# More constant products on TensorE between the router and the first expert slot

**Profiler page.** One profiled execution on the slowest core, in us unless ns is written; L12 is line 12 of the kernel. 1 busy time (PEld: TensorE's weight loads), 2 busy tenths in 40 slices (PEclk: granted clock), 3 DMA queues, 4 the chain that ended last, 5 costly groups with the idle time before them and its releaser, 6 DMA issues.

```text
span 935.9 us, 16792 instructions
## 1 busy us (share of the span) xinstructions
PE 913.9 (98%) x5593; PEld 803.3 (86%) x5594; DVE 462.0 (49%) x756; ACT 326.5 (35%) x765; POOL 288.6 (31%) x310
## 2 busy tenths in 40 slices
PE   9999995999999999999999999999999999999998
PEld 6888872888888888888799999999999999999997
DVE  5888868855517477573064332333333333333223
ACT  5666671444444444444332122112122112121111
POOL 2333353368668588865200000100010011001000
PEclk9999996999999999999999999999999999999999
DMA  7777773656346266354040000100010001000000
GB/s 170 181 182 178 223 263 95 232 181 213 122 148 224 79 224 214 123 164 161 23 136 1 23 23 1 46 12 11 23 34 11 22 25 42 0 0 23 12 1 34
DMA packets 94070, 90.77 MB, mean 97 GB/s; under 512 B 65712, under 2 KB 66160, under 8 KB 94032
## 3 DMA queue, kind: packets, MB, share of 16 engines
q1 hardware_dynamic: 82480, 63.75, 22.9%
q0 software_dynamic: 7808, 19.96, 6.5%
q10 hardware_dynamic: 3744, 6.58, 1.9%
HBM read 74.24 MB, written 16.02 MB: 96 GB/s over the span
## 4 chain that ended last, share of the span: by engine, by line
PE 96%; DVE 2%; ACT 1%; issue 0%; ACTq 0%; DVEq 0%
PE ps L1620 32%; PE ps L1638 16%; PE ps L1519 15%; PE ps L1538 15%; PE ps L1380 4%; PE ps L1358 3%; PE ps L1368 2%; PE ps L1550 2%; PE ps L1334 2%; PE ps L1492 1%; PE ps L1348 1%; PE ps L1436 1%; PE ps L1424 1%; PE ps L1322 1%; PE ps L1597 1%
## 5 line engine op out<-in xcount | busy, mean ns | idle before, releaser
L1620 PE MATMUL ps<-n_t,arena 128*128 (+1 forms) x1728 | 312.8, 335 | 0.0
L1620 PEld LDWEIGHTS ps<-n_t,arena 128*128 128x128 f32 x1728 | 303.4, 188 | 6.1
L1638 PE MATMUL ps<-arena,u_split 128*128 128x512 f32 x648 | 162.8, 395 | 0.9 <-DVE u_split L1257 0.9
L1519 PE MATMUL ps<-arena,x_t 128*128 x600 | 144.5, 397 | 1.0 <-ACT x_t L824 1.0
L1538 PE MATMUL ps<-arena,h_t 128*128 x600 | 143.3, 394 | 1.1 <-DVE h_t L1288 1.1
L1638 PEld LDWEIGHTS ps<-arena,u_split 128*128 128x128 f32 x648 | 119.5, 188 | 23.5 <-ACT u_split L927 1.3
L1519 PEld LDWEIGHTS ps<-arena,x_t 128*128 128x128 f32 x600 | 112.1, 190 | 23.9 <-issue 1.6
L1538 PEld LDWEIGHTS ps<-arena,h_t 128*128 128x128 f32 x600 | 111.0, 188 | 24.1 <-issue 1.5
L1250 DVE TENSOR_TENSOR act_u<-act_u,ps 128x384 f32<-128x384 f32 x72 | 39.8, 552 | 178.1 <-ACT act_u L916 178.1
L1050 DVE TENSOR_TENSOR arena<-stage,arena 128x2048 fp32r<-128x2048 f32 x39 | 117.8, 3020 | 1.3
L1047 DVE CAST arena<-stage 128x2048 fp32r<-128x2048 f32 x39 | 56.4, 1445 | 100.8 <-PE ps L1538 99.3
(11 more groups left out here) (191 smaller groups left out, 901.9 us busy)
## 6 DMA issues: line engine op xcount, KB each, us to landing
stage<-in_moe_w_dram SPq DMA_DIRECT2D x30, 1024.0 KB, 5.2
y_slots<-y_out ACTq DMA_DIRECT2D x25, 256.5 KB, 2.7
x_g<-x_rows SPq DMA_DIRECT2D x18, 256.0 KB, 5.1
v_local<-in_v_dram SPq DMA_DIRECT2D x24, 128.0 KB, 2.8
stage<-in_moe_w_gate_dram SPq DMA_DIRECT2D x3, 1024.0 KB, 5.1
stage<-in_moe_w_val_dram SPq DMA_DIRECT2D x3, 1024.0 KB, 5.0
stage<-in_moe_w_out_dram SPq DMA_DIRECT2D x3, 1024.0 KB, 5.3
qk_in<-in_q_dram SPq DMA_DIRECT2D x24, 96.0 KB
```

The source lines that it names most:

```text
L1519: last = mm_(ps[:, f, :], x_t[:, pa, cc, :], arena[:, bass.ds(off + col, 512)], start=cc == 0 and n == 0, stop=cc == KD - 1 and n == 2)
L1620: last = mm_(ps[:, 2 * n + j % 2, 0:MT], arena[:, col:col + P], rows, start=cc == 0 and i == 0, stop=cc == KD - 1 and i == 2)
L1638: last = mm_(ps[:, 4 + t, :], u_split[:, j % 2, pa, t * P:(t + 1) * P], arena[:, at + pb * CH:at + pb * CH + 512], start=j == 0 and i == 0 ...
```

**Starting point.**

- median of 3 runs: 937.23 us (935.58 to 937.64)
- profiled execution: 937.52 us, span 935.9 us
- TensorE busy: 913.9 us, 98% of the span
- VectorE / ScalarE / GpSimd busy: 49% / 35% / 31%
- granted TensorE clock, mean: 0.991 of full
- the chain that ended last: TensorE 96%, VectorE 2%, ScalarE 1%

**Task.**

```
attn = masked_softmax(q @ k.T / 8) @ v        # 4 x 8 heads, 576 x 64; local or strided mask
x = attn as (2304, 512)
logits = x @ w_gate;  e_idx = argmax(logits)  # 8 experts
gate_w = softmax(logits)[e_idx];  eom = sigmoid(x @ w_output_gate)[e_idx]
for e in range(8):                            # each token goes to one expert
    h = relu(x[e_idx == e] @ w1[e])           # 512 -> 1024
    out[e_idx == e] = gate_w * eom * (h @ w2[e])
x = out
xn = x / rms(x) * rms_g
g = xn @ w_gate2;  out = (silu(g) * (xn @ w_val)) @ w_out    # 512 -> 1536 -> 512
```

**Patch.**

`spin` is called in three new places and with other counts in the old ones: 9 times before the wait for the experts (`hot_ready`), 27 times behind the two counting products, twice ahead of the second and third batch of the list, 9 times (5 before) behind the list, and 3 times (2 before) behind each of the two table reads. Two waits on constants move up, ahead of the wait for `hot_ready`. Nothing else changes.

```
-SPINS = 5
+SPINS = [9, 27, 2, 9, 3]
...
             transpose_logits(NM - 1)
-            pe.wait_ge(hot_ready, 2)
             pe.wait_ge(cst_dve, 4)
             pe.wait_ge(cst, 5)
+            spin(SPINS[0], bank=3)
+            pe.wait_ge(hot_ready, 2)
...
             mm_(ps[:, 2, 0:NT * E], before[:, :], hot, start=True, stop=True).then_inc(ranks_ready, 1)
+            spin(SPINS[1], bank=3)
             for t in range(NT):
                 if t == 0:
                     pe.wait_ge(parts_ready, 2)
                 if t % HOT == 0:
+                    if t:
+                        spin(SPINS[2], bank=3)
                     pe.wait_ge(places_ready, t // HOT + 1)
...
             pe.wait_ge(cst_act, 1)
-            spin(SPINS, bank=3)
+            spin(SPINS[3], bank=3)
             pe.wait_ge(routed, 2)
             e0 = expert_of(0)
-            spin(2, bank=3)
+            spin(SPINS[4], bank=3)
             off0 = place_of(0)
-            spin(2, bank=3)
+            spin(SPINS[4], bank=3)
             transpose_slot(0, 0)
```

**After the run.** About level: a run takes 0.17% less time than it did.

| | before | after |
|---|---|---|
| median | 937.64 us (935.58 to 939.62, 15 runs) | 935.16 us (934.28 to 937.35, 15 runs) |
| ratio | | 0.9983, 95% interval 0.9976 to 0.9990 |
| profiled execution | 937.52 us, span 935.9 us | 937.13 us, span 935.5 us |
| TensorE busy | 913.9 us, 98% | 921.8 us, 99% |
| mean granted clock | 0.991 | 0.998 |

The kernel became faster, by 0.17%. The medians differ by 2.5 us, the ratio says 1.6 us (0.9 to 2.3 us), and the two profiled executions differ by only 0.4 us. The ratio has an interval and is the one to go by. The three differ because the times of either kernel fall into groups.

The account below looks back on a forecast made before the run. TensorE was taken as the bound from 161.69 us on. Savings of 1.7 us (slot 0's first product group), 0.46 us (transposes) and some 0.3 us (last batch, products ahead of transposes) sum to 2.5 us: 934.7 us, range 933.6 to 936.4.

Parts of the forecast that it names:

- The main cause: Between router and slot 0: new products fill TensorE's waits, the clock stays full, and slot 0 saves most of 2.5 us.
- the last term: List's last batch and the products ahead of slot 0's transposes: at full clock they save some 0.3 us.
- What bounds: From 161.69 us on TensorE runs its products nearly without a gap; nearly all saved before slot 1 reaches the end.
- The step that failed: Ahead of slot 0: the clock falls to half at about 148.3 us and comes back at about 165.4 us.
- The chance of 0.70: Whole kernel: faster by over 0.2%, chance 0.70; within 0.2% had 0.21, slower by over 0.2% had 0.09.
- What was thought spare: Products behind the list: they end before the tables are written.
- The way to the other side: Behind the counts: clock falls inside the 27 products, list and gather some 4 us late, slot 0 gains nothing, 941 us.

**Why the time came out as predicted, and what of it did not.**

**The main cause: the clock held up to slot 0.** The prediction had TensorE's clock stay full through the filled waits, and slot 0 start at full clock. It did. In the two profiles slot 0's first product group went from 7.46 to 5.76 us and its transposes from 1.06 to 0.60 us, and with 0.43 us ahead of them the stretch from the first count to slot 1's group went from 24.46 to 21.86 us. That is 2.60 us, where 2.5 us had been summed; only the last term was somewhat low, 0.3 us for 0.43 us. That the clock is the cause, and not the extra products, shows where some of them were left out. With the products ahead of the counts and behind them but none added between the batches of the list or near slot 0, the clock fell at 158.5 us, the group took 7.55 us, and the kernel took 937.0 us (ratio 0.9997, 0.9988 to 1.0006): no gain clear of noise. From the first count to slot 1's group it took 24.30 us.

**What bounds.** It was said that TensorE sets the end from slot 0 on and that what is saved reaches it. That holds: in the two profiles slot 1's group begins 0.18 us earlier than before, the gated layer's products at 560 us begin 0.35 us earlier (560.23 against 560.58 us), and the span ends 0.4 us earlier. Nothing is given back on the way. The stretch's 2.60 us is compared there with a start that was 2.4 us later.

**The step that failed: one execution was taken for the kernel.** The prediction read the clock's fall at 148.3 us and its return at 165.4 us from one trace and took both as fixed. They aren't. In another execution of the same kernel the clock was back at 161.2 us, slot 0's group took 5.76 us without any change, and the time was 935.22 us. Of 46 executions of the kernel before, 8 were of this kind by their time (935.18 to 935.76 us) and mean clock (0.992 or 0.993), though only this one was traced; of 21 others, 1 was. Against it the change has only 1.06 us to win in this stretch (22.92 less 21.86 us). This is one reason why the ratio gives 1.6 us where the profiles' stretch gives 2.6.

**What was luck.** The forecast was 934.7 us, at most 936.4 us, and the changed kernel's median is 935.16 us. That it comes so close is in part luck. This median stands in the larger group of its executions, 9 of 15; with two more of the 15 in the other group it would have been 936.61 us, above the range. The median of the kernel before, 937.64 us, stands in its slower group (13 of 15 took 937.14 us or more), so the medians set the slower group of one kernel against the faster of the other and differ by 2.5 us. By the ratio the gain is 0.17% (0.10 to 0.24%). The chance of 0.70 had been put on more than 0.2% and 0.21 on less; by the ratio it came out as the less likely of the two, though the interval leaves both open.

**The second loss, which wasn't foreseen.** In 6 of 15 executions the changed kernel had a mean clock of 0.998 and took 936.61 to 937.35 us; in the other 9 it had 1.0 and took 934.28 to 935.23 us. The profiled one of the 6 lost the clock for 3.4 us at the end of the attention, ahead of all that was changed. With three constant products in each of the attention's last two units and four ahead of a transpose of the router, none of 11 executions fell below 1.0, and the median was 934.65 us, ratio 0.9976 (0.9967 to 0.9985). So the slower group goes with the lost clock; that the filling makes the kernel faster than the changed one isn't shown clear of noise, as the intervals overlap. Comparing its trace with that of the changed kernel puts 1.55 us on this loss and 0.94 us on slower first products at the program's start. The changed kernel executes the same instructions up to the router as the one before, so I take the loss to be no effect of the change, which isn't shown. A changed kernel without the 27 products behind the counts had it in its trace too. Whether the kernel before has it stays open: the same filling made to it gave 0.9994 (0.9985 to 1.0003), and no trace of it taken here shows the loss.

**What was thought spare was needed.** The prediction treated the products behind the list as harmless and put the risk on the 27 behind the counts. The runs show the reverse. With all the new products but the 27 the kernel took 935.9 us (0.9989, 0.9980 to 0.9999), as the clock fell at 153.3 us but was back at 160.2 us. In the executions whose mean clock speaks against a loss in the attention's tail it took 934.97 to 935.84 us, against 934.28 to 935.23 us with the 27: they are worth little. With the 27 as the only addition it took 936.91 us (1.0002, 0.9991 to 1.0012). That the products near slot 0 would do without any ahead of them was not tried.

**The way to the other side** was that the clock falls inside the 27 and delays the list by some 4 us, for 941 us. With the 27 alone this mechanism appeared: they took 8.63 us and the list came 2.2 us late. It cost less than was said, as the clock was back at 152.3 us, in the middle of them, and at full clock again for slot 0's group (5.73 us), which the prediction had ruled out in this case. In the trace of the changed kernel nine products fill the 2.2 us before the counts and the clock stays full there, as it does in the two other traces with these nine and the 27.

**Why two groups of times at all.** The program's start varies between executions while the instructions are the same: the first 12 constant products took 4.17, 4.24, 4.53, 4.58, 4.87, 5.14, 5.30 and 5.30 us in the eight traces. Seven later ones took 1.68 us, at which pace 12 would take 2.9 us, so most of the first ones ran slower. The clock column reads 1.00 there in all eight traces, so that the clock rises at varying moments is read from the durations and not seen in it. Both traces with 5.30 us, and no other, lost the clock in the attention's tail (in two of the others the tail was filled). The Trainium skill (TensorE: Matmul & The Clock Gate, Part 1: The HAM clock gate) says that the hardware watches TensorE's activity at a rhythm of its own that does not restart with a kernel, and that the switch therefore falls at varying times. The traces agree that it varies: their durations spread over 1.1 us. Two traces are few, so the link between start and tail is a likely reading, not a shown one.

**What to carry to other kernels.**

Where a wait of TensorE precedes its dense work, fill the whole chain of waits up to the first dense product: here the last few microseconds ahead of slot 0 decided the gain, and filling the long early wait alone won nothing that could be measured. Before a small gain is judged, list mean clock and time of every execution: groups of times that go with groups of clock say that a single profile shows one case of several. Search the stretches ahead of the change, too, at 1 to 2 us each, since 40 slices of 23 us hid a loss of 1.55 us.

**What the runs showed of the hardware.**

- The clock fell without a long idle stretch. In the attention's tail of the changed kernel no wait between 119 and 123 us was over 0.57 us, and TensorE was busy 1.39 of 2 us at 120 to 122 us; the clock fell at 122.8 us in one execution and not in others. Behind the list, with fewer products there, it fell at 158.5 us after an idle stretch of 1.98 us, only 5.9 us after 27 products had run without a gap at full clock (146.56 to 152.57 us); all 11 executions of that kernel had a mean clock of 0.995 or 0.996.
- Behind the router's last product the code is the same in the four traces without the nine products ahead of the counts: a wait of 2.1 to 2.2 us, then two counts. The clock fell 1.3, 1.5, 3.9 and 4.4 us after that last product. In the first case (145.5 us) 27 products that came about 1.5 us later began at half clock.
- The same idle chain cost the clock from about 147.5 to 161.2 us in one execution of the kernel before and from 148.3 to 165.4 us in another, 13.7 against 17.1 us. Slot 1's group begins 1.54 us sooner after the first count in the one with the shorter loss, and the executions took 935.22 and 937.52 us.
- Constant products at half clock are not free once they are many: 27 of them took 8.63 us with the clock half for most of the time, against 6.01 us, and the list behind them began 2.2 us later.
